# Denominators of 15 token blocks summed by adding DMA transfers, with the reciprocal root and Newton steps at a later place

**Profiler page.** One profiled execution on the slowest core, in us unless ns is written; L12 is line 12 of the kernel. 1 busy time (PEld: TensorE's weight loads), 2 busy tenths in 40 slices (PEclk: granted clock), 3 DMA queues, 4 the chain that ended last, 5 costly groups with the idle time before them and its releaser, 6 DMA issues.

```text
span 1362.7 us, 18865 instructions
## 1 busy us (share of the span) xinstructions
PE 1331.4 (98%) x7064; PEld 1208.0 (89%) x7064; DVE 1228.6 (90%) x1522; ACT 1067.6 (78%) x1432; POOL 369.7 (27%) x212
## 2 busy tenths in 40 slices
PE   6999999999999999999999999999999999999977
PEld 6889899899899899899899899899899899899977
DVE  8778988999999998998999999999998998889998
ACT  4578887887888788787887888788787887788986
POOL 0534232332313223132332323223132331200111
PEclk9999999999999999999999999999999999999989
DMA  9200201102121120211102121120211102001000
GB/s 247 76 33 17 65 16 57 42 1 71 27 72 27 32 68 0 72 28 56 43 1 72 28 71 28 31 69 1 70 28 57 39 1 63 28 12 28 12 8 18
DMA packets 46587, 58.49 MB, mean 43 GB/s; under 512 B 5024, under 2 KB 34210, under 8 KB 46496
## 3 DMA queue, kind: packets, MB, share of 16 engines
q1 hardware_dynamic: 46288, 57.06, 14.1%
q10 hardware_dynamic: 144, 0.23, 0.1%
q0 software_dynamic: 64, 0.00, 0.0%
HBM read 39.18 MB, written 16.52 MB: 41 GB/s over the span
## 4 chain that ended last, share of the span: by engine, by line
PE 90%; DVE 3%; ACT 3%; issue 2%; DMA 1%; SPq 0%; DVEq 0%; ACTq 0%
PE ring L428 50%; PE acc L461 39%; ACT work L661 1%; ACT work L669 1%; ACT work L658 0%; ACT work L659 0%; DVE work L966 0%; DVE work L959 0%; ACT work L653 0%; DVE work L989 0%; DVE work L953 0%; SPq L344 0%; DVE work L850 0%; DVE work L980 0%; DVE u L947 0%
## 5 line engine op out<-in xcount | busy, mean ns | idle before, releaser
L461 PE MATMUL acc<-out_w,work 128*128 128x192 f32 x2048 | 365.4, 327 | 4.5 <-DVE work L989 4.5
L461 PEld LDWEIGHTS acc<-out_w,work 128*128 128x128 f32 x2048 | 340.7, 191 | 9.5 <-DVE work L989 4.8
L428 PE MATMUL ring<-yt,in_w 128*128 128x512 f32 (+1 forms) x1360 | 333.6, 386 | 8.7 <-DMA yt<-ys 7.0
L658 ACT ACTIVATE work<-ring,coef 128x512 f32<-128x512 f32 (+1 forms) x256 | 171.5, 670 | 187.6 <-PE ring L428 187.6
L428 PEld LDWEIGHTS ring<-yt,in_w 128*128 128x128 f32 x1360 | 246.6, 190 | 53.1 <-issue 7.6
L461 PE MATMUL acc<-out_w,u 128*128 128x192 f32 x1536 | 282.8, 327 | 1.2 <-DVE u L947 1.2
L802 POOL TENSOR_TENSOR mixed<-mixed,prod 128x768 f32<-128x768 f32 (+1 forms) x90 | 192.2, 2135 | 329.6 <-DVE work L973 323.2
L428 PE MATMUL ring<-xt,gate_w 128*128 128x512 f32 (+1 forms) x1020 | 262.4, 387 | 0.7 <-DVE xt L907 0.5
L461 PEld LDWEIGHTS acc<-out_w,u 128*128 128x128 f32 x1536 | 255.8, 190 | 7.0 <-DVE u L947 1.5
L428 PE MATMUL ring<-xt,val_w 128*128 128x512 f32 (+1 forms) x1020 | 251.7, 377 | 0.0
L428 PEld LDWEIGHTS ring<-xt,val_w 128*128 128x128 f32 x1020 | 185.1, 188 | 35.1
(11 more groups left out here) (77 smaller groups left out, 880.7 us busy)
## 6 DMA issues: line engine op xcount, KB each, us to landing
window<-in_x_dram SPq DMA_DIRECT2D x14, 960.0 KB, 5.2
out_dram<-zsb SPq DMA_DIRECT2D x15, 384.0 KB, 2.6
x_turned<-blocks SPq DMA_DIRECT2D x52, 96.0 KB, 2.0
y_turned<-y_stage SPq DMA_DIRECT2D x52, 96.0 KB, 2.0
xt<-x_turned SPq DMA_DIRECT2D x13, 256.0 KB, 2.6
xt<-x_turned SPq DMA_DIRECT2D x26, 128.0 KB, 2.8
yt<-y_turned SPq DMA_DIRECT2D x13, 256.0 KB, 3.0
yt<-y_turned SPq DMA_DIRECT2D x26, 128.0 KB, 2.9
```

The source lines that it names most:

```text
L428: last = nc.tensor.matmul(dst, wt[:, c], xs[:, 0:n], start=at == 0, stop=at == 4)
L461: last = nc.tensor.matmul(dst, src[:, n * P:(n + 1) * P], w[:, i, :], start=i == 0 and n % 2 == 0, stop=i == last_i and n % 2 == 1, skip_g ...
L658: nc.scalar.activation(den(n), h, ACT.Abs, scale=coef[:, 6:7])
```

**Old kernel.**

| what | before |
|---|---|
| profiled execution, its own time | 1363 us (span 1362.7 us) |
| median of the runs | 1365.12 us |
| DVE busy | 1228.6 us (90%) |
| ACT busy | 1067.6 us (78%) |
| POOL busy | 369.7 us (27%) |
| chain that ended last, share of PE | 90% |
| denominator on DVE (L966), 128 x 1024 | 162.9 us, 128 times, mean 1273 ns |
| quadratic (L953) and cubic (L959) on DVE, one tile | mean 652 and 710 ns |
| ACT waits for a hidden tile from PE (L658) | 187.6 us, 122 times |
| software queue of the DMA engines | 64 packets, 0.00 MB |

**Reference program.**

```python
# attention-like mixing: softmax over K = 7 taps per head, then a causal window sum
w = softmax(weight_gen)                      # (2, 4096, 8, 7)
x = einsum('bshk,bskhg->bshg', w, windows(x))    # (8192, 192)
# first layer, d_ff 1536
y = (sigmoid(x @ w_gate) * (x @ w_val)) @ w_out
# second layer, d_ff 2048
h = y @ w_in
P = a[0] + a[1] * h + a[2] * h**2 + a[3] * h**3
Q = 1.0 + abs(b[0]) * abs(h) + abs(b[1]) * h**2
out = (P / (Q + 1e-06)) @ w_out2
```

**Patch.** The denominators of the pairs below `LATE_PAIR` (the 15 blocks ahead of the last two) are no longer made by VectorE. ScalarE scales the tile by the root of beta before it squares it, and GpSimd issues a DMA transfer for each pair that adds the square to `|b0 h|` within SBUF. The root of beta is made once, early on. The reciprocal root of the last quarter's four tiles stands behind the first hidden tile of the next quarter, and its square behind that, ahead of the second sigmoid. On VectorE the Newton product, reciprocal and quotient of that quarter follow the second cubic step. GpSimd's mixing steps wait on other semaphores.

```diff
--- before.py
+++ after.py
@@ -146,8 +146,9 @@
         y_turned = nc.dram_tensor("y_turned", (D, T), F32).ap()
         u1 = [sb(f"u1_{n}", [P, T]) for n in range(NU)]
         work = sb("work", [P, (16 + 2 * NPAIRS) * T])
-        coef = sb("coef", [P, 8])
+        coef = sb("coef", [P, 16])
         qconst = sb("qconst", [P, 1])
+        tiny = sb("tiny", [P, 1])
 
         def slots(at, count, j):
             w = tokens(j)
@@ -250,6 +251,9 @@
         s_t3 = sem("cubic_ready")
         s_q = sem("denominator_ready")
         s_late_q = sem("late_denominator_ready")
+        s_added_q = sem("denominator_added")
+        s_inverse = sem("inverse_root_of_beta_ready")
+        s_root = sem("root_of_beta_step")
         s_late_abs = sem("late_abs_ready")
         s_rs = sem("rsqrt_ready")
         s_t = sem("rsqrt_squared")
@@ -656,7 +660,11 @@
                                          bias=coef[:, 6:7]).then_inc(s_abs, 1)
                 else:
                     nc.scalar.activation(den(n), h, ACT.Abs, scale=coef[:, 6:7])
-                    nc.scalar.activation(sqr(n), h, ACT.Square).then_inc(s_abs, 1)
+                    if n // 2 < LATE_PAIR:
+                        wait(act, s_root, 5)
+                        nc.scalar.activation(sqr(n), h, ACT.Square, scale=coef[:, 8:9]).then_inc(s_abs, 1)
+                    else:
+                        nc.scalar.activation(sqr(n), h, ACT.Square).then_inc(s_abs, 1)
                 wait(act, s_out2, n - 2 * NPAIRS + 1)
                 nc.scalar.activation(num(n), h, ACT.Identity, scale=coef[:, 3:4],
                                      bias=coef[:, 2:3]).then_inc(s_t1, 1)
@@ -664,8 +672,11 @@
             def rsqrt(q):
                 if not 0 <= q < 4 * NCH:
                     return
-                act.wait_ge(s_q, 2 * q + 2 - late_until(2 * q + 1))
-                wait(act, s_late_q, late_until(2 * q + 1))
+                if 2 * q < LATE_PAIR:
+                    act.wait_ge(s_added_q, 16 * (2 * q + 2))
+                else:
+                    act.wait_ge(s_q, q - LATE_PAIR // 2 + 1)
+                    act.wait_ge(s_late_q, late_until(2 * q + 1))
                 nc.scalar.activation(sqr(4 * q, 4), den(4 * q, 4), ACT.Abs_reciprocal_sqrt,
                                      bias=qconst[:, 0:1]).then_inc(s_rs, 1)
 
@@ -723,17 +734,22 @@
                         split_high(c)
                 if k == 4:
                     split_high(15)
-                rsqrt_squared(q - 1)
                 if (k - OFF2) % 4 == 2:
                     z_copy((k - OFF2 - 2) // 4 - 1)
                 hidden(n)
+                rsqrt(q - 1)
                 if k % 4 == 0:
                     y_copy(k // 4 - 1)
                 if k % 4 == 3 and k > 3:
                     x_twice(k // 4 + 1)
+                rsqrt_squared(q - 1)
                 sigmoid(m + 1)
                 if k == 3:
                     second_x_high(0)
+                if k == 2:
+                    act.wait_ge(s_ident, 2)
+                    nc.scalar.activation(coef[:, 9:10], coef[:, 7:8], ACT.Abs_reciprocal_sqrt,
+                                         bias=tiny[:, 0:1]).then_inc(s_inverse, 1)
                 hidden(n + 1)
                 if k % 4 == 3 and k > 3:
                     x_high(k // 4 + 1)
@@ -745,7 +761,6 @@
                 if k == 0:
                     for c in range(8, 10):
                         split_high(c)
-                rsqrt(q)
                 if k % 4 == 0 and k > 3:
                     exponential((k + 1) // 4 + 2)
                 if k == 3:
@@ -764,8 +779,7 @@
                     y_copy((k - 1) // 4 - 1)
                 if k >= LAST + 1 and k % 4 == 1:
                     y_high((k - 1) // 4 - 1)
-                if k >= LAST + 1:
-                    rsqrt(q - 1)
+                rsqrt(q - 1)
                 sigmoid(m)
                 if (k - OFF2) % 4 == 2:
                     z_copy((k - OFF2 - 2) // 4 - 1)
@@ -960,7 +974,7 @@
                                                op0=ALU.add, op1=ALU.mult).then_inc(s_t3, 1)
 
             def denominator(p):
-                if not 0 <= p < N2 // 2 or late(p):
+                if not LATE_PAIR <= p < N2 // 2 or late(p):
                     return
                 dve.wait_ge(s_abs, 2 * p + 2)
                 nc.vector.scalar_tensor_tensor(out=den(2 * p, 2), in0=sqr(2 * p, 2), scalar=coef[:, 7:8],
@@ -988,6 +1002,20 @@
                 dve.wait_ge(s_t3, 2 * p + 2)
                 nc.vector.scalar_tensor_tensor(out=num(2 * p, 2), in0=num(2 * p, 2), scalar=coef[:, 0:1],
                                                in1=den(2 * p, 2), op0=ALU.add, op1=ALU.mult).then_inc(s_g, 1)
+
+            def root_of_beta():
+                beta, root, inverse, rest = (coef[:, c:c + 1] for c in (7, 8, 9, 10))
+                dve.wait_ge(s_inverse, 1)
+                nc.vector.tensor_tensor(root, beta, inverse, ALU.mult).then_inc(s_root, 1)
+                dve.wait_ge(s_root, 1)
+                nc.vector.tensor_tensor(rest, root, root, ALU.mult).then_inc(s_root, 1)
+                dve.wait_ge(s_root, 2)
+                nc.vector.tensor_tensor(rest, beta, rest, ALU.subtract).then_inc(s_root, 1)
+                dve.wait_ge(s_root, 3)
+                nc.vector.tensor_tensor(rest, rest, inverse, ALU.mult).then_inc(s_root, 1)
+                dve.wait_ge(s_root, 4)
+                nc.vector.scalar_tensor_tensor(out=root, in0=rest, scalar=0.5, in1=root, op0=ALU.mult,
+                                               op1=ALU.add).then_inc(s_root, 1)
 
             for b in range(B):
                 p0 = b * (P // B)
@@ -1020,11 +1048,10 @@
                 if k == 5:
                     for step in range(2, 6):
                         soft(3, step)
-                quotient(p - 3)
-                newton_product(p - 1)
-                newton_product(p - 2)
                 quadratic(n)
                 cubic(n)
+                if k == 4:
+                    root_of_beta()
                 gated(m + 1)
                 if k == 0:
                     early_product(2)
@@ -1043,7 +1070,6 @@
                     soft(3, 1)
                 if k % 4 == 2 and k > 2:
                     x_turn((k + 1) // 4 + 1)
-                denominator(p)
                 quadratic(n + 1)
                 if k % 4 == 1 and k > 8:
                     for step in range(2, 6):
@@ -1053,9 +1079,10 @@
                 cubic(n + 1)
                 if k % 4 == 0:
                     y_low(k // 4 - 1)
-                reciprocal(p - 1)
+                newton_product(p - 2)
+                newton_product(p - 1)
+                reciprocal(p - 2)
                 quadratic(n + 2)
-                denominator(p + 1)
                 gated(m + 2)
                 if k == 0:
                     split_low(8)
@@ -1070,8 +1097,9 @@
                 if k % 4 == 2 and k > 4:
                     for step in range(2):
                         soft((k + 3) // 4 + 2, step)
-                reciprocal(p - 2)
+                reciprocal(p - 1)
                 quotient(p - 2)
+                quotient(p - 1)
                 if k % 4 == 3:
                     y_turn((k + 1) // 4 - 1)
                 if k == 3:
@@ -1082,7 +1110,8 @@
             for k in range(LAST, NK):
                 m, n, p = 3 * k, 4 * (k - OFF2), 2 * (k - OFF2)
                 gated(m)
-                quotient(p - 3)
+                if k > LAST:
+                    quotient(p - 3)
                 gated(m + 1)
                 newton_product(p - 2)
                 gated(m + 2)
@@ -1110,6 +1139,7 @@
             pool.dma_start(coef[:, 0:4], coef_a.partition_broadcast(P)).then_inc(s_coef, 16)
             pool.dma_start(coef[:, 4:6], coef_b.partition_broadcast(P)).then_inc(s_coef, 16)
             nc.gpsimd.memset(qconst[:, :], Q_CONST)
+            nc.gpsimd.memset(tiny[:, :], 1e-30)
             nc.gpsimd.memset(ident[:, :], 0.0).then_inc(s_ident, 1)
             pool.wait_ge(s_ident, 1)
             nc.gpsimd.affine_select(out=ident[:, :], in_=ident[:, :], compare_op=ALU.not_equal, fill=1.0,
@@ -1119,17 +1149,27 @@
 
 
                 quarter = 4 * c - 5 + k // 4
-                if k % 4 in (0, 3):
-                    wait(pool, s_e, 2 * (quarter - OFF2 - 1) + 2)
-                elif k % 4 == 1:
-                    wait(pool, s_r[1], quarter - OFF2 - 1 + 1)
+                if k % 4 == 0:
+                    wait(pool, s_g, 2 * (quarter - OFF2 - 1))
                 elif k % 4 == 2:
-                    wait(pool, s_t3, 4 * (quarter - OFF2 - 1) + 3)
-
-            for c in range(EARLY, NCH):
-                for k in range(MIXES):
-                    slot(c, k)
-                    mix(pool, c, k)
+                    wait(pool, s_r[0], quarter - OFF2)
+
+            def add_square(p):
+                if not 0 <= p < LATE_PAIR:
+                    return
+                pool.wait_ge(s_abs, 2 * p + 2)
```

(12 more changed lines are left out.)

**Predicted.** The prediction took TensorE, busy for 1331.4 us of the span, to bound the kernel. Its terms summed as 1365 + 87 + 35 + 15 = 1502 us; it predicted 1500 us, range 1420 to 1600.

**Effect.** The edit cost 15.7% of the run time.

| kernel | median | against before |
|---|---|---|
| before | 1365.12 us | |
| changed | 1580.03 us (1579.92 and 1580.13) | ratio 1.157, 95% interval 1.154 to 1.161 |

The account below looks back on a forecast made before the run.

Parts of the forecast that it names:

- TensorE bounds the kernel: Whole kernel: TensorE busy 1331.4 us at full clock; taking 162.9 us of adds off VectorE wins little.
- The chain from the first hidden tile to the value product that needs the second tile's bank: Each of some 60 quarters: root work on ScalarE makes 12.0 us where 10.55 are free; 1.45 us each, 87 us.
- Softmax and the splitting of x: One quarter of four each: their steps lie on the same chain, about 2.5 us more per block, 35 us.
- A second loop: Reciprocal, two GpSimd mixing steps, adding transfer, root: 16.4 us plus transfer, 5.6 us of it hidden; 15 us on average.
- The rival: Hidden tiles and sigmoids ahead of TensorE absorb the 1.45 us per quarter: 1368 us; chance of within 2% 0.08.

**Why the prediction was right in its direction and cause, and short in its size.**

The main cause of the 214.9 us is the new place of the reciprocal root, its square and two table loads on ScalarE: they stand between the first hidden tile of a quarter and the sigmoid, the second hidden tile and the cubic step that TensorE needs for its next bank. With the changed order alone, no transfer and no add left, the kernel takes 1576.3 us; with the old order and no adds it takes 1370.9 us. So the order accounts for 205 us and the rest of the change for about 10 us. The order of VectorE and GpSimd changed together with ScalarE's, and no run has theirs without ScalarE's. That ScalarE's place is what counts is shown by two things: with its square of the root cut from 2048 columns to 4 (1.7 us less in a quarter) the changed kernel took 1449.8 us in place of 1580.0; and in the trace ScalarE works without a pause from the first hidden tile to its last pass over the second, and VectorE's quadratic step follows 0.03 us behind that pass. VectorE's steps for softmax and for splitting lengthen the chain in three quarters of four, as told below.

- *TensorE bounds the kernel, and 163 us off VectorE win next to nothing.* Right. In the old order with the denominators left out, VectorE was busy for 1065 us in place of 1229, and the time was 1370.9 us against 1366.0.
- *The chain from the first hidden tile to the value product that needs the second tile's bank takes 12.0 us and 10.55 are free, so each of some 60 quarters grows by 1.45 us.* Right in kind, small in size. The trace after has 12.54 us, 1.99 more than is free, and a quarter with nothing else in the chain (the plain quarter) went from 20.5 to 22.6 us. Up to 0.15 us of that growth comes behind the chain, as a product behind a wait takes 1.42 us where 1.30 is usual. (The prediction called this product the second value product of the quarter; it is the third, and the time it read is that of the third.) The term that was mis-sized is ScalarE's own: the three passes up to the table load took 1.95 us where 1.70 was put, the square up to its successor 1.93 where 1.81 was put, the second three passes 1.94 where 1.85 was put. The 1.70 and 1.81 are distances to a successor that overlapped in the kernel before, and the scaled square takes 0.69 us in the trace where the unscaled one takes 0.60. By the Trainium skill ("ScalarE: Activation LUTs", section "What ACT_TABLE_LOAD costs") each operand that is a pointer adds about 93 ns to an activation, and activations back to back overlap by as much. The trace agrees with both: 0.60 and 0.69 us for the two squares, and a square of 1.91 us whose successor started 1.81 us after it. Half a microsecond in 60 quarters is 30 us. That the chain is paid for one to one was shown by cutting the square to 4 columns: 1.7 us less in a quarter took the plain quarter from 22.6 to 20.9 us, and the kernel to 1449.8 us.
- *Softmax and the splitting of x add 2.5 us in each block.* Nearly right for these two, but two terms were left out. A block grew by 13.2 us: 8.6 in the plain chains of its four quarters and 4.6 on top, which are 1.2 in the softmax quarter, 0.8 where y is split, and 2.7 where x is split. Of the 2.7, about 1.6 are the fall of the clock: with the short square that quarter had 1.1 on top and no fall. So softmax and x are 1.2 + 1.1 = 2.3 us. The splitting of y and the clock the prediction put at nothing; it took the full granted clock of before for granted in a kernel that would have gaps. At half clock the changed kernel spent 88 us and the one before 11, and the difference is worth at most 38 us.
- *A second loop, from VectorE's reciprocal through GpSimd's mixing steps and the transfer to the root, costs 15 us.* Wrong. A transfer landed 4.6 us after its issue, less than the 5.6 us that were reckoned as hidden (from a loop of 16.4 us, for which no rows were given), and the root waited for one once, for 2.6 us. With the transfers left out and the order kept, the kernel took 1576.3 us in place of 1580.0. By the Trainium skill ("DMA: Bandwidth & Descriptors", section "Anatomy of one DMA — SWDGE (gpsimd) path") a transfer issued by GpSimd takes about 2 us plus its bytes at 436 GB/s, an estimate of 3.2 us for 512 KB. The trace has 4.6 us for the adding one, and the trace decides.
- *The rival, that hidden tiles and sigmoids run far enough ahead of TensorE to take up the 1.45 us.* It did not happen: no quarter of the steady part stayed at 20.5 us.

In sum the prediction's terms came to 1502 us, with a range up to 1600, and 1580 were measured. Of the 78 us between them about 41 are the plain chain (0.69 us more than reckoned, in 60 quarters; some 30 of them ScalarE's longer passes), up to 38 the clock, and 11 the splitting of y; the loop that did not cost gave 15 us back. That these add up to nearly 78 is not proof of each: the clock's share is an upper bound, and the start of the kernel was not taken apart.

The transfers are not free everywhere. With the old order kept and the denominators summed by the transfers, the kernel took 1411.5 us, 40.6 us more than without any add. The root then stood 3.0 us on average in 60 quarters for a landing, and TensorE's waits for the sigmoid behind it went from 0.5 to 22.6 us. VectorE was also busy for 38 us more, with reciprocals and quotients that fell beside GpSimd's mixing steps; how much of the 40.6 us that is, is not shown. The changed order does hide the landing; it pays five times as much for that.

**What to carry to other kernels.**

Before work is moved on an engine that is only 78% busy, find what comes after it in that engine's order and which buffer its consumer must free: here 10.55 us lay between a product and the next use of its neighbour's bank, and 6.6 us of root work and table loads were put beside 6.0 us of other work. Follow every bank of the ring, not one: with the root moved just ahead of the first hidden tile the wait went to another bank and the kernel still took 1532.5 us. And count such a chain by distances from start to start in the new neighbourhood, with the clock as a term of its own once TensorE gets gaps.

**What the runs showed of the hardware that was not expected.**

- The granted clock fell in a kernel with short gaps of TensorE. The changed kernel's mean granted clock was 0.972 (before: 0.996), with TensorE still busy for 89% of the span; behind a gap of 1.85 us the clock was at its lower level (0.50) and a product took 2.3 us that takes 1.3 elsewhere. With the chain 1.7 us shorter the mean clock was 0.993 and there was no such stretch before 1305 us. The gap alone does not settle it: behind one of 1.94 us a product took 1.43 us.
- Adds on GpSimd slow VectorE, where adding transfers in the same places did not. With tensor adds on GpSimd in place of the transfers (2.72 us for 128 x 1024) VectorE's quotient beside them went from 1.27 to 2.11 us, and the kernel took 1668.7 us. With the transfers the quotient took 1.27 us. Two quotients that met an add ended 2.28 us after the add's end, where such a pair takes 2.47 us. By the Trainium skill ("SBUF — State Buffer", section "Who interferes with whom") a VectorE operation with two SBUF inputs and a GpSimd operation that reads SBUF shut each other out for a whole instruction. The trace agrees, by the 2.28 us above.
- In the changed order, transfers that move 61 MB more and take the software queue to a fifth of the 16 engines' span cost nothing beyond the spread of the runs: 1580.0 us with them, 1576.3 without. They do delay other transfers: a 96 KB write of the turned x landed 4.9 us after its issue with them and 2.0 without (medians), and the 384 KB store of the output 5.0 and 2.5. The chain that ended last has none of it: DMA stands there at 0%.
